# Moving the first tile's softmax weights and running sum from SBUF to PSUM

**Profile.** One profiled execution on the slowest core, in us unless ns is written; L12 is line 12 of the kernel. 1 busy time (PEld: TensorE's weight loads), 2 busy tenths in 40 slices (PEclk: granted clock), 3 DMA queues, 4 the chain that ended last, 5 costly groups with the idle time before them and its releaser, 6 DMA issues.

```text
span 1212.9 us, 27594 instructions
## 1 busy us (share of the span) xinstructions
PE 1164.7 (96%) x10080; PEld 1090.0 (90%) x10080; DVE 880.5 (73%) x1208; ACT 750.7 (62%) x1296; POOL 737.2 (61%) x546
## 2 busy tenths in 40 slices
PE   0888999999999999999999999999999999999998
PEld 0676789999999999989999998998889988899997
DVE  7769768587795868779586886858778685876442
ACT  1676565665656566566665657666665656656564
POOL 7695656556565655656565565655656565565554
PEclk9999999999999999999999999999999999999999
DMA  5221000000010000001000000000000000000000
GB/s 148 80 95 35 34 2 18 32 17 32 3 46 0 17 32 17 32 0 49 0 17 32 17 32 0 26 23 17 32 17 32 0 17 32 13 0 3 11 1 27
DMA packets 13879, 31.50 MB, mean 26 GB/s; under 512 B 1316, under 2 KB 7586, under 8 KB 13856
## 3 DMA queue, kind: packets, MB, share of 16 engines
q1 hardware_dynamic: 13856, 31.19, 8.1%
HBM read 24.89 MB, written 6.29 MB: 26 GB/s over the span
## 4 chain that ended last, share of the span: by engine, by line
PE 92%; DVE 6%; DMA 1%; issue 1%; ACT 1%; SPq 0%; DVEq 0%
PE h L334 24%; PE h L318 19%; PE acc L376 16%; PE acc L366 13%; PE acc L356 11%; PE acc L347 8%; DVE tap L820 1%; DVE conv L800 1%; DVE g_full L836 1%; DMA x_tile<-in_x 1%; PE acc L414 1%; PE acc L418 0%; DVE pre L827 0%; DVE conv L820 0%; DVE conv_tail L810 0%
## 5 line engine op out<-in xcount | busy, mean ns | idle before, releaser
L1002 POOL TENSOR_TENSOR g_lo<-g_full,g_hi 128x512 fp32r<-128x512 f32 x511 | 691.6, 1354 | 460.3 <-ACT g_hi L601 459.3
L601 ACT ACTIVATE g_hi<-g_full 128x512 fp32r<-128x512 f32 x512 | 322.6, 630 | 113.8 <-PE acc L376 100.9
L840 DVE SCALAR_TENSOR_TENSOR g_full<-pre,h 128x512 f32<-128x512 f32 x256 | 174.1, 680 | 139.0 <-ACT pre L588 138.9
L827 DVE TENSOR_SCALAR pre<-h 128x512 f32<-128x512 f32 x240 | 165.6, 690 | 140.5 <-PE h L334 139.6
L585 ACT ACTIVATE pre<-pre 128x512 f32<-128x512 f32 x240 | 151.8, 633 | 173.5 <-DVE pre L827 171.6
L588 ACT ACTIVATE pre<-h 128x512 f32<-128x512 f32 x256 | 153.4, 599 | 129.8 <-PE h L334 126.6
L318 PE MATMUL h<-feed_hi,in_lo 64*128 64x512 f32 x512 | 205.5, 401 | 5.8 <-DVE g_full L836 2.9
L347 PE MATMUL acc<-g_lo,out_tail 64*128 64x512 f32 x508 | 200.2, 394 | 5.9 <-POOL g_lo L1002 5.9
L334 PE MATMUL h<-feed_hi,in_lo 64*128 64x512 f32 x512 | 204.7, 400 | 0.0
L356 PE MATMUL acc<-g_lo,out_tail 64*128 64x512 f32 x508 | 202.2, 398 | 0.0
L347 PE MATMUL acc<-g_hi,out_tail 64*128 64x512 f32 x508 | 202.1, 398 | 0.0
(11 more groups left out here) (117 smaller groups left out, 3312.6 us busy)
## 6 DMA issues: line engine op xcount, KB each, us to landing
x_tile<-in_x SPq DMA_DIRECT2D x14, 960.0 KB
result<-o_tile SPq DMA_DIRECT2D x16, 384.0 KB, 2.3
stage_out<-in_moe_w_out SPq DMA_DIRECT2D x8, 384.0 KB, 4.7
stage_in<-in_moe_w_in SPq DMA_DIRECT2D x8, 256.0 KB, 3.2
stage_tail<-in_moe_w_in SPq DMA_DIRECT2D x16, 128.0 KB, 3.5
gen<-in_weight_gen SPq DMA_DIRECT2D x16, 112.0 KB, 2.2
x_tile<-in_x SPq DMA_DIRECT2D x1, 768.0 KB
x_tile<-in_x SPq DMA_DIRECT2D x2, 283.5 KB
```

The costliest lines, as they stand in the source:

```text
L601: nc.scalar.activation(g_hi[:, f % RING, :], g_full[:, f % RING, :], ACT.Copy).then_inc(hi_ready, 1)
L827: nc.vector.tensor_scalar(pre[:, f % RING, :], h_bank[f % RING][:, :], 0.0, None, ALU.min).then_inc(min_ready, 1)
L840: nc.vector.scalar_tensor_tensor(out=g_full[:, slot, :], in0=pre[:, slot, :], scalar=1.0, in1=h_bank[slot][:, :], op0=ALU.min, op1=ALU.mul ...
L1002: nc.gpsimd.tensor_tensor(g_lo[:, slot, :], g_full[:, slot, :], g_hi[:, slot, :].bitcast(F32), ALU.subtract).then_inc(lo_ready, 1)
```

**Old kernel.**

| what | us |
|---|---|
| median of 3 runs | 1214.85 |
| lowest, highest run | 1214.27, 1217.87 |
| the profiled execution, its own time | 1214.74 |
| its span in the profile | 1212.9 |
| TensorE (PE) busy | 1164.7 (96%) |
| VectorE (DVE) busy | 880.5 (73%) |
| ScalarE (ACT) busy | 750.7 (62%) |
| GpSimd (POOL) busy | 737.2 (61%) |
| PE busy from 0 to 30 us | 0.23 |
| DVE busy from 0 to 30 us | 21.91 |

**Computes.**

```python
# attention: for each token, 7 taps over the last 7 tokens, softmax weights for each of 8 heads
w = exp(weight_gen - max(weight_gen, -1)); w = w / (sum(w, -1) + 1e-9)      # [B, S, 8, 7]
x = einsum("bshk,bskhg->bshg", w, x_pad[:, idx, :].reshape(B, S, 7, 8, 24)) # [B, S, 192]
x = x.reshape(8192, 192)
# first expert layer, 192 -> 2048 -> 192
h = x @ moe_w_in;   g = where(h > 0, h, exp(min(h, 0)) - 1);   x = g @ moe_w_out
# second expert layer, 192 -> 2048 -> 192
h = x @ moe2_w_in;  g = h * clip(h + 3, 0, 6) / 6;             out = g @ moe2_w_out
```

**Patch.** The four `h` banks become one PSUM tensor, cut into the same four slices. For tile 0 alone, ScalarE copies the finished softmax weights into bank 0 of it, and VectorE reads the weights from there; its running sum over the taps stands in banks 1 and 2 in place of the SBUF tile `conv`. The last add of tile 0 still writes `conv` and `conv_tail` in SBUF, from which TensorE transposes. GpSimd's two taps go on reading the weights from SBUF, and the other 15 tiles are as before.

```diff
-        h_bank = [psum(f"h{i}", [P, cols]) for i in range(RING)]
+        h_all = psum("h", [P, RING, cols])
+        h_bank = [h_all[:, i, :] for i in range(RING)]
+
+        soft_first = h_all[:, 0, 0:tile_rows * heads * taps]
+        conv_first = h_all[:, 1:3, :].rearrange("p b c -> p (b c)")[:, 0:tile_rows * d_model]
...
-        def tap_shares(k):
+        def tap_shares(k, shares):
             rows_k = x_tile[:, k:k + tile_rows, :].rearrange("p r (h g) -> p (r h) g", g=group)
-            return rows_k, by_tap(soft[:, :])[:, :, k:k + 1].to_broadcast([P, groups, group])
+            return rows_k, by_tap(shares)[:, :, k:k + 1].to_broadcast([P, groups, group])
...
             soften(0)
+            act.wait_ge(att, 6)
+            nc.scalar.activation(soft_first, soft[:, :], ACT.Copy).then_inc(soft_moved, 1)
...
-                total = conv[:, :, :].rearrange("p r (h g) -> p (r h) g", g=group)
+                if isinstance(t, int) and t == 0:
+                    rows_sum = conv_first.rearrange("p (r d) -> p r d", d=d_model)
+                    shares = soft_first
+                else:
+                    rows_sum, shares = conv[:, :, :], soft[:, :]
+                total = rows_sum.rearrange("p r (h g) -> p (r h) g", g=group)
...
-                                ins = nc.vector.tensor_tensor(dst, conv[:, :, f_], by_row[:, :, f_], ALU.add)
+                                ins = nc.vector.tensor_tensor(dst, rows_sum[:, :, f_], by_row[:, :, f_], ALU.add)
...
                                 if isinstance(t, int) and t == 0:
                                     dve.wait_ge(x_cleared, len(starts))
+                                    dve.wait_ge(soft_moved, 1)
...
-                            ins = nc.vector.tensor_tensor(dst, *tap_shares(k), ALU.mult)
+                            ins = nc.vector.tensor_tensor(dst, *tap_shares(k, shares), ALU.mult)
...
-                nc.gpsimd.tensor_tensor(parts[i], *tap_shares(taps - 2 + i), ALU.mult).then_inc(tap_pool, 1)
+                nc.gpsimd.tensor_tensor(parts[i], *tap_shares(taps - 2 + i, soft[:, :]), ALU.mult).then_inc(tap_pool, 1)
```

More of the change, by code:

```diff
@@ L156, in build_program @@
         soft_exp = sem("soft_exp")
+        soft_moved = sem("soft_moved")
         x_turned = sem("x_turned")
```

**Estimate beforehand.** TensorE bounds the running loop, but VectorE's chain bounds the start before the first matmul. About 10 us go there, a little is given back for possibly late loads: 1205.2 us, range 1202 to 1209.5.

**After the run.** Faster: a run takes 0.73% less time than it did.

The changed kernel took 1206.62 us (median of four runs, 1204.99 to 1207.46), the kernel before 1214.64 us (median of four, 1214.27 to 1217.87): a ratio of 0.9927, with a 95% interval of 0.9906 to 0.9947. That is 8.0 us less. The profiled execution took 1207.3 us with a span of 1205.5 us, 7.4 us under the span before.

A forecast was written before the change was run, and what follows sets the result against it.

The forecast's parts named there:

- VectorE's operations of the first attention: Tile 0's attention: nine operations at 0.96 to 1.02 us, closing pieces 0.68 and about 0.42; about 9.9 us instead of 20.1.
- The first transpose: End of the first tile's attention: moves from 29.7 to about 19.6 us, and the rest of the program follows.
- GpSimd's first four weight cuts: Before the first matmul: GpSimd speeds up too, cuts end near 20 us, and later cuts keep ahead.
- The added ScalarE copy: Before the first attention: the copy is free, because VectorE waits for x then.
- The way to the other side: First attention: PSUM operand leaves VectorE on the contended path, alternation stays, small extra PSUM costs; 1215.5 us.
- the small amount given back: First phase: loads issued only some 4 us earlier may come just late, giving back a little of about 10 us.

**Why the prediction was right, and which term of it was mis-sized.**

The main cause of the gain: in the kernel before, VectorE's multiplies and adds had both inputs in SBUF and lost time to GpSimd, which worked beside them on SBUF. With one input in PSUM they lose nothing that can be seen. The stretch from the first multiply to the first transpose fell from 20.23 to 9.61 us, and as TensorE does nothing useful before it, what follows starts earlier by that, less 0.48 us by which x happened to land later.

That contention, and not the speed of PSUM, is the cause was shown by holding GpSimd back with everything in SBUF: the nine operations then took about 0.95 us each, as with PSUM, where in the kernel before all but the first had taken 1.4 to 2.5 us. That one input in PSUM is enough, wherever the result goes, was shown by each half of the change: with the weights alone in PSUM the multiplies took 950 ns and the adds 1434 ns, with the running sum alone the adds took 956 ns and the multiplies 1799 ns. The Trainium skill, on its page "SBUF — State Buffer", section "Who interferes with whom", says that a VectorE instruction with two SBUF inputs contends with a GpSimd instruction that reads SBUF, and that one with at most one SBUF input, outside VectorE's 2-port performance modes, doesn't. These runs agree with it, at means of 1434 to 1799 ns with two SBUF inputs against 950 ns with one, for 768 elements.

Point by point. VectorE's operations of the first attention were forecast to take 9.9 us instead of 20.1, from the first multiply to the end of the last closing piece; they took 9.47 (10.02 to 19.49 us). The first transpose was forecast for 19.6 us; it came at 19.63. That it fits so closely is partly luck: x landed 0.48 us later than the forecast took it to, and the operations were 0.4 us quicker. GpSimd's first four weight cuts were to end near 20 us and did so at 19.34 us (18.61 + 0.73), ahead of the first matmul at 21.92 us. The added ScalarE copy, 0.36 us at 5.62 us, lay wholly in the wait for x. The way to the other side, that an operand in PSUM doesn't take VectorE off the contended path, did not come to pass.

The forecast of 1205.2 us was 1.4 us below the measured 1206.62. The mis-sized term is the small amount given back, some 0.45 us (the first transpose was to come 10.1 us earlier and the end 9.65), which the forecast put down to loads that might come late for the first phase. The first of these loads was indeed issued 4.46 us earlier (19.37 instead of 23.83 us), but the profile shows no engine waiting for a load between 20 and 100 us. What was given back behind the first transpose in the profiled execution was 2.74 us, of which 2.19 us lie before VectorE's seventh clamp of the second tile's hidden values (at 88.64 us), and these were TensorE's clock: it stood at half from 57.7 to about 64.5 us, and from 59.85 us TensorE set the end. The other 0.55 us stay unexplained. A second profiled execution of the same kernel had its clock falls elsewhere, lost nothing there, and took 1204.12 us. A further 0.48 us went to x, which landed later; that varied from 8.76 to 10.19 us between executions whatever the kernel. So the span of this change was 10.6 us under that of the kernel before where the fall missed the stretch in which TensorE catches up, and 7.4 us under it where it hit, which cost about 2.2 us. The medians of two sets of runs, on two occasions, were 8.0 and 10.6 us under the kernel before; in how many of the runs without a profile the fall hit is not known.

What the traces show ahead of the harmful fall is an idle time of TensorE, in its last wait for GpSimd before the second tile's attention ends. That wait was 3.15 us in the change's first execution and 3.13 us with GpSimd held back, the two executions with the harmful fall; in the change's second execution, in the kernel before and in the two half changes it was 1.59 or 1.60 us. These are the matmuls that ended it in the two executions of the change, with the idle time and its releaser at the end:

```profile
56.43 0.49 PE L352 MATMUL acc<-g_lo,out_tail 64*128 64x512 f32 x1 [3.15 <-POOL g_lo L1015]
56.45 0.49 PE L352 MATMUL acc<-g_lo,out_tail 64*128 64x512 f32 x1 [1.59 <-POOL g_lo L1015]
```

In the four with the shorter wait the clock had already fallen once shortly before, so that TensorE came later to that wait. With 35 useless transposes in TensorE's waits the idle time was 1.04 us and the clock didn't fall there; but that is one profiled execution, and why the earlier fall comes in one execution and not in another of the same program was not settled.

**What to carry to other kernels.**

When VectorE's operations on SBUF take uneven times, look at what GpSimd does in the same microseconds: if the same operation is quick while GpSimd is idle, give it one input in PSUM. Banks that the start of the kernel doesn't use yet are free for that, and either half of such a move may bring most of the gain (here 7.2 of the 10.6 us of that stretch). Where TensorE waits for others and then has to catch up, look at the granted clock of the catch-up before explaining a difference of a few microseconds: here a fall of the clock that landed on it cost about 2 us, and it came in one execution and not in another of the same program. A second profiled execution shows whether the difference stays.

**What the runs showed of the hardware.**

- GpSimd loses to the contention too: its 768-element multiply fell from 2297 to 1542 ns, and its 512-element cut from 1.98 to 1.27 us, when only VectorE's operands were moved.
- An add with one input and its output in PSUM took 956 ns for 768 elements beside a busy GpSimd, the same as the SBUF operation without GpSimd beside it (952 ns). PSUM as such cost VectorE nothing that can be seen.
- At TensorE's start, matmuls of 512 columns of one row half followed each other every 0.43 us from 24.67 to 25.95 us in the changed kernel, and every 0.23 us from about 31 us on, yet the profile's granted clock reads 1.00 for the whole of that time. Where the column reads 0.50 in the same execution, from 60.77 to 63.75 us, the spacing is 0.43 us as well. So the column doesn't show the slow level at the start; the spacing of the matmuls does:

```profile
24.67 0.62 PE L323 MATMUL h<-feed_hi,in_hi 64*128 64x512 f32 x1
...
25.09 0.62 PE L323 MATMUL h<-feed_lo,in_hi 64*128 64x512 f32 x1
...
25.52 0.62 PE L323 MATMUL h<-feed_tail,in_tail_hi 64*128 64x512 f32 x1
...
25.95 0.62 PE L323 MATMUL h<-feed_tail,in_tail_lo 64*128 64x512 f32 x1
```
